# Attention scores at contraction depth 64, router logits by column groups, and one weight product in plain float32

## What was changed

Scores: q and k each have a high and a low part of depth 64, held twice, once in partitions 0 to 63 and once in 64 to 127; the first half of a tile's keys is taken by matmuls on the first set of partitions, the second half by matmuls on the other, three terms each (high with high, high with low, low with high), into two PSUM banks. Logits: four tiles of x are transposed into one buffer, four matmuls with 32 weight columns each write four partition groups of one bank (one for each quarter of the model dimension), and a small matmul sums the four groups and turns the result back. The product of w3 and w_out uses the loaded float32 tensors (w3 comes transposed from the host), so its splits and w3's transposes go. Eight tiles of x instead of four are loaded ahead, before the last pair, and the load of the first unit's second weight follows the stores of the product.

```diff
+KB = 3
...
-XB = 4
-WB = XB + 2
+XB = 8
+EARLY = 12
+WB = 6
+LG = 4
+NG = -(-TT // LG)
...
-            for par in range(2):
-                pair(ITS - 1, par, last=True)
             load_w34(ITS - 1)
-
+            pair(ITS - 1, 0, last=True)
             for i in range(2):
-                sp.wait_ge(x_stored[i], 48 * (ITS - 1))
+                sp.wait_ge(x_stored[i], 48 * EARLY // 2)
             for n in range(XB):
                 sp.dma_start(keep.x_in[n], x_dram[n * P:(n + 1) * P, :]).then_inc(keep.x_loaded[n], 16)
+            pair(ITS - 1, 1, last=True)
             store(ITS - 1, 1)
...
-                for half in range(2):
-                    a, b = half * KH, (half + 1) * KH
-                    if t < PACK:
-                        cols = slice(t // 2 * P, t // 2 * P + P)
-                        for r, kT in enumerate((k_hi, k_lo)):
-                            last = nc.tensor.matmul(slot(t)[:, half, :], q_st[par][:, t % 2, cols],
-                                                    kT[par][:, t % 2, a:b], start=(r == 0), stop=(r == 1))
-                    else:
-                        cols = slice(FULL * P, QW)
-                        for r, kT in enumerate((k_hi, k_lo)):
-                            nc.tensor.matmul(slot(t)[:, half, :], q_st[par][:, 0, cols], kT[par][:, 0, a:b],
-                                             start=(r == 0), stop=False)
-                        e = min(b, FULL * P)
-                        for r, kT in enumerate((k_hi, k_lo)):
-                            last = nc.tensor.matmul(slot(t)[:, half, 0:e - a], q_st[par][:, 1, cols],
-                                                    kT[par][:, 1, TAIL + a:TAIL + e], start=False, stop=(r == 1 and e == b))
-                            if e < b:
-                                last = nc.tensor.matmul(slot(t)[:, half, e - a:KH], q_st[par][:, 1, cols],
-                                                        kT[par][:, 1, 0:TAIL], start=False, stop=(r == 1))
+                if t < PACK:
+                    heads, cols = ((t % 2, t % 2),), slice(t // 2 * P, t // 2 * P + P)
+                else:
+                    heads, cols = ((0, 0), (1, 2)), slice(FULL * P, QW)
+                terms = [(h, kb, q, k) for h, kb in heads for q, k in ((q_hi, k_hi), (q_hi, k_lo), (q_lo, k_hi))]
+                for n, (h, kb, q, k) in enumerate(terms):
+                    for half in range(2):
+                        rows = slice(half * HD, (half + 1) * HD)
+                        last = nc.tensor.matmul(slot(t)[:, half, :], q[par][rows, h, cols], k[par][rows, kb, :],
+                                                start=(n == 0), stop=(n == len(terms) - 1))
                 last.then_inc(scores_done, 1)
...
-        MID = 4 * FC + 6
+        MID = 3 * FC + 5
...
-            for w_raw, w, sem in ((keep.w1_raw, w1, keep.w1_loaded), (keep.w2_raw, w2, keep.w2_loaded)):
+            def load_first(w_raw, w, sem):
                 e = sp.value_load(keep.unit_expert[0:1, 0:1], min_val=0, max_val=NE)
                 sp.dma_start(w_raw[:], w.rearrange("e (c p) n -> e p c n", p=P)[bass.ds(e, 1)].rearrange(
                     "a p c n -> p (a c) n")).then_inc(sem, 16)
+
+            load_first(keep.w1_raw, w1, keep.w1_loaded)
             for i in range(FC):
                 sp.wait_ge(w34_copied, i + 1)
                 sp.dma_start(w34_v[i], w34_sb[i % WB]).then_inc(w34_stored[i % WB], 16)
+            load_first(keep.w2_raw, w2, keep.w2_loaded)
+
+        X_BANK = (0, 1, 6)
+
+        def tiles_of(g):
+            return min(LG, TT - LG * g)
...
+            for c in range(DC):
+                src = ident[:, c * RW:c * RW + 2 * NE]
+                if c == 0:
+                    nc.gpsimd.tensor_copy(pick_sum[:], src).then_inc(sum_ready, 1)
+                else:
+                    pool.wait_ge(sum_ready, c)
+                    nc.gpsimd.tensor_tensor(pick_sum[:], pick_sum[:], src, ALU.add).then_inc(sum_ready, 1)
...
-            for c in range(FC):
-                pool.wait_ge(wo_hi_done, c + 1)
-                nc.gpsimd.tensor_tensor(wo_lo[:, c, :], wo_nat[:, c, :], as_f32(wo_hi[:, c, :]),
-                                        ALU.subtract).then_inc(wo_lo_done, 1)
-
...
-            def transpose_w3(n):
-
-                jc, i0 = n // 2, 4 * (n % 2)
-                if n >= 2:
-                    pe.wait_ge(w3_lo, n - 1)
-                for a in range(4):
-                    last = nc.tensor.transpose(ps[:, 6 + n % 2, a * P:(a + 1) * P],
-                                               w3_nat[:, i0 + a, jc * P:(jc + 1) * P], ident[:])
-                last.then_inc(w3T_done, 1)
+            def copied(n):
+                return (xT_odd if n % 2 else xT_even), n // 2 + 1
 
             def transpose_x(n):
                 pe.wait_ge(x_loaded[n % XB], 16 * (n // XB) + 16)
-                if n >= 2:
-                    pe.wait_ge(xT_copied, n - 1)
+                if n >= len(X_BANK):
+                    pe.wait_ge(*copied(n - len(X_BANK)))
                 for c in range(DC):
-                    last = nc.tensor.transpose(ps[:, n % 2, c * P:(c + 1) * P], x_in[n % XB][:, c * P:(c + 1) * P], ident[:])
+                    last = nc.tensor.transpose(ps[:, X_BANK[n % len(X_BANK)], c * P:(c + 1) * P],
+                                               x_in[n % XB][:, c * P:(c + 1) * P], ident[:])
                 last.then_inc(xT_done, 1)
 
-            def logits(n):
-                pe.wait_ge(xT_copied, n + 1)
-                if n >= 2:
-                    pe.wait_ge(logit_copied, n - 1)
+            def logit_parts(g):
+                n = tiles_of(g)
+                for t in range(LG * g + n - 2, LG * g + n):
+                    pe.wait_ge(*copied(t))
+                if g >= 2:
+                    pe.wait_ge(part_copied, g - 1)
                 for c in range(DC):
-                    last = nc.tensor.matmul(ps[:, 2 + n % 2, 0:LW], xT[n % 2][:, c, :], wr[:, c, :],
-                                            start=(c == 0), stop=(c == DC - 1))
+                    last = nc.tensor.matmul(ps[c * RW:(c + 1) * RW, (3, 7)[g % 2], 0:n * P], wr[:, c, :],
+                                            xT[g % 2][:, c, 0:n * P], start=True, stop=True)
+                last.then_inc(part_done, 1)
+
+            def logit_sums(g):
+                if g == 0:
+                    pe.wait_ge(sum_ready, DC)
+                pe.wait_ge(part_copied, g + 1)
+                for i in range(tiles_of(g)):
+                    last = nc.tensor.matmul(logit[:, LG * g + i, :], part_sb[g % 2][:, i * P:(i + 1) * P], pick_sum[:],
+                                            start=True, stop=True)
                 last.then_inc(logit_done, 1)
-
-
 
             for n in range(TT):
                 transpose_x(n)
-                if n < NT3:
-                    transpose_w3(n)
-                if n >= 1:
-                    logits(n - 1)
-            logits(TT - 1)
+                g, i = n // LG - 1, n % LG
+                if i == 0 and g >= 0:
+                    logit_parts(g)
+                if i == 1 and g == NG - 2:
+                    logit_parts(g + 1)
+                if i == 1 and g >= 0:
+                    logit_sums(g)
+            logit_sums(NG - 1)
 
             def product(i, jc):
 
-                if (i, jc) == (0, 0):
-                    pe.wait_ge(wo_lo_done, FC)
-                    pe.wait_ge(w3_lo, NT3)
                 if i >= 2 and jc == 0:
                     pe.wait_ge(w34_copied, i - 1)
-                for r, (a, b) in enumerate(((w3T_hi, wo_hi), (w3T_hi, wo_lo), (w3T_lo, wo_hi))):
-                    last = nc.tensor.matmul(ps[:, 4 + i % 2, :], a[:, jc, i * P:(i + 1) * P], b[:, jc, :],
-                                            start=(jc == 0 and r == 0), stop=(jc == FC - 1 and r == 2))
+                last = nc.tensor.matmul(ps[:, 4 + i % 2, :], w3T_raw[:, jc, i * P:(i + 1) * P], wo_nat[:, jc, :],
+                                        start=(jc == 0), stop=(jc == FC - 1))
                 if jc == FC - 1:
                     last.then_inc(w34_done, 1)
...
+            def part_copy(g):
+                cols = slice(0, tiles_of(g) * P)
+                act.wait_ge(part_done, g + 1)
+                if g >= 2:
+                    act.wait_ge(logit_done, g - 1)
+                nc.scalar.activation(part_sb[g % 2][:, cols], ps[:, (3, 7)[g % 2], cols], ACT.Copy).then_inc(part_copied, 1)
+
+            for n in range(1, TT, 2):
+                g = n // LG
                 act.wait_ge(xT_done, n + 1)
-                if n >= 2:
-                    act.wait_ge(logit_done, n - 1)
-                nc.scalar.activation(xT[n % 2], ps[:, n % 2, :].rearrange("p (c t) -> p c t", c=DC), ACT.Copy).then_inc(xT_copied, 1)
-                if n < NT3:
-                    jc, i0 = n // 2, 4 * (n % 2)
-                    act.wait_ge(w3T_done, n + 1)
```

(142 more changed lines are left out.)

## What the kernel has to compute

```python
# attention: batch 4, heads 8, sequence 576, head size 64
scores = scale * np.matmul(q, k.transpose(0, 1, 3, 2))
thresh = np.max(scores, axis=-1, keepdims=True) - tau
scores = np.where(scores >= thresh, scores, -1000000000.0)
attn = softmax(scores)                       # rows, 1e-9 in the denominator
x = (attn @ v) laid out as (2304, 512)
# mixture of experts, 8 experts of 512 -> 1024 -> 512
noisy_logits = x @ w_gate + np.log1p(np.exp(x @ w_noise)) * noise
top2 = ...                                   # two largest per token, softmax of the two
x = sum over the two experts of top2_w * (np.maximum(x @ w1[e], 0.0) @ w2[e])
# gated layer
h = (x @ w1) * (x @ w2) @ w3
return h @ w_out                             # w3: 1024x1024, w_out: 1024x512
```

## Baseline

| | before |
|---|---|
| time, median of three | 1211.52 us |
| the profiled execution | 1210.36 us, span 1208.6 us |
| TensorE (PE) busy over the span | 1163.4 us, 96% |
| VectorE (DVE), ScalarE (ACT), GpSimd (POOL) busy | 38%, 41%, 39% |
| attention, 17.8 to 317.8 us: PE, DVE, ACT busy | 294.99, 229.18, 207.87 us of 300 |
| product and routing decisions, 352.5 to 421.3 us: PE busy | 58.54 us of 68.80 |
| dense part, 421.3 us to the end: PE busy | 771.56 us of 787.30 |

### Its profile

How to read it: one execution, slowest core, us unless ns; L and a number is a source line. 1 busy time by engine, 2 the same in 40 slices (tenths; PEclk the granted TensorE clock), 3 DMA queues, 4 the chain that set the end, 5 groups by cost and what they waited for, 6 DMA issues and landing times.

```text
span 1208.6 us, 20525 instructions
## 1 busy us (share of the span) xinstructions
PE 1163.4 (96%) x6960; PEld 999.7 (83%) x6960; DVE 462.9 (38%) x1006; ACT 496.7 (41%) x951; POOL 467.3 (39%) x544
## 2 busy tenths in 40 slices
PE   5999999999899799999999999999959999999998
PEld 4677677676697598989898998989859999898997
DVE  6777777777356421212121211212123131231211
ACT  4677676766551242334333333333342122231211
POOL 4766667664120244546464645555441000000000
PEclk9999999999999899999999999999979999999999
DMA  5332433421423534333333242324230201112000
GB/s 176 107 129 99 140 120 130 140 84 51 131 73 122 200 121 167 101 131 113 117 116 130 100 141 87 138 95 129 95 121 1 79 12 67 41 37 78 9 18 27
DMA packets 57234, 120.11 MB, mean 99 GB/s; under 512 B 10032, under 2 KB 18224, under 8 KB 57200
## 3 DMA queue, kind: packets, MB, share of 16 engines
q1 hardware_dynamic: 50400, 97.64, 23.7%
q0 software_dynamic: 6800, 22.03, 5.6%
HBM read 97.89 MB, written 21.76 MB: 99 GB/s over the span
## 4 chain that ended last, share of the span: by engine, by line
PE 64%; DVE 1%; DMA 1%; ACT 0%; issue 0%; SPq 0%; POOLq 0%; DVEq 0%; ACTq 0%
PE ps L1189 18%; PE ps L1201 18%; PE ps L1237 17%; PE ps L1251 8%; PE ps L1169 2%; PE ps L1212 1%; DMA k_w_raw<-y_scratch 0%; DVE e_w_lo L1368 0%; DMA y_scratch<-e_y_sb,e_dest 0%; DVE e_xT_lo L1362 0%; DVE k_w_raw L1389 0%; DVE e_xT_lo L1395 0%; SPq L1086 0%; ACT e_w_hi L1265 0%; ACT k_w_raw L1311 0%
## 5 line engine op out<-in xcount | busy, mean ns | idle before, releaser
L1120 POOL TENSOR_TENSOR e_w_lo<-k_w_raw,e_w_hi 128x512 fp32r<-128x512 f32 (+1 forms) x97 | 160.2, 1667 | 70.3 <-ACT e_w_hi L1265 69.4
L1189 PE MATMUL ps<-e_xT_hi,e_w_hi 128*128 128x312 f32 x512 | 157.8, 308 | 0.2 <-issue 0.2
L1189 PE MATMUL ps<-e_xT_lo,e_w_hi 128*128 128x312 f32 x512 | 157.4, 307 | 0.0
L1189 PE MATMUL ps<-e_xT_hi,e_w_lo 128*128 128x312 f32 x512 | 157.3, 307 | 0.0
L1377 DVE SCALAR_TENSOR_TENSOR e_hT_lo<-ps,e_hT_hi 128x312 fp32r<-128x312 f32 x128 | 61.8, 483 | 195.9 <-ACT e_hT_hi L1286 195.9
L504 DVE TENSOR_REDUCE neg_max<-ps 128x1 f32<-128x576 f32 x144 | 109.0, 757 | 63.6 <-PE ps L330 59.3
L1237 PE MATMUL ps<-e_xT_hi,e_w_hi 128*128 128x384 f32 x384 | 129.2, 337 | 1.6 <-DVE e_xT_lo L1395 1.6
L1237 PE MATMUL ps<-e_xT_hi,e_w_lo 128*128 128x384 f32 x384 | 129.0, 336 | 0.0
L1237 PE MATMUL ps<-e_xT_lo,e_w_hi 128*128 128x384 f32 x384 | 129.0, 336 | 0.0
L1201 PE MATMUL ps<-e_w_hi,e_hT_hi 128*128 128x512 f32 (+1 forms) x320 | 128.5, 402 | 0.0
L1201 PE MATMUL ps<-e_w_hi,e_hT_lo 128*128 128x512 f32 (+1 forms) x320 | 125.2, 391 | 0.0
(11 more groups left out here) (206 smaller groups left out, 2326.7 us busy)
## 6 DMA issues: line engine op xcount, KB each, us to landing
k_w_raw<-in_moe_w SPq DMA_DIRECT2D x18, 2048.0 KB, 8.4
a_q_raw<-in_q SPq DMA_DIRECT2D x15, 640.0 KB, 4.5
a_k_raw<-in_k SPq DMA_DIRECT2D x15, 576.0 KB, 5.6
k_w_raw<-y_scratch SPq DMA_DIRECT2D x10, 768.0 KB, 5.5
v_sb<-in_v SPq DMA_DIRECT2D x16, 352.0 KB, 2.8
k_raw<-x_scratch SPq DMA_DIRECT2D x18, 256.0 KB, 2.7
out<-e_x_rows SPq DMA_DIRECT2D x18, 256.0 KB, 2.0
x_scratch<-e_x_rows SPq DMA_DIRECT2D x16, 256.0 KB, 2.3
```

Source lines behind the costliest of these rows:

```text
L1120: nc.gpsimd.tensor_tensor(lo[:, c, :], raw[:, c, :], as_f32(hi[:, c, :]), ALU.subtract).then_inc(lo_sem, 1)
L1189: last = nc.tensor.matmul(ps[:, 2 * (f % 2) + half, 0:HALF], w[:, c, f * P:(f + 1) * P], x[:, c, cols], start=(c == 0 and r == 0), stop=(c ...
```

## Timing with the edit

Slower: a run takes 0.89% more time than it did.

The changed kernel takes 1221.72 us (median of four runs, 1220.07 to 1222.56) against 1211.57 us before, measured beside it: a ratio of 1.0089, 95% interval 1.0076 to 1.0102. It is slower by about 10 us; the forecast was 12 us faster.

What follows compares the result with a forecast made beforehand. TensorE was taken to set the time where the change acts (in attention busy 295 of 300 us). Scores -12, logits -15 and product +15 us sum to -12 us: 1199 us, range 1178 to 1232.

Steps and rivals of the forecast that it cites:

- The product, forecast +15 us: Product of w3 and w_out, before the dense block: longer float32 steps +11 us, some 4 us more idle at routing decisions.
- The scores, forecast -12 us: Attention scores: row halves side by side save 22 us over 16 pairs; array-shape changes take some 10 us back.
- new changes of array shape: Attention: scores to v products costs 0.22 us where 0.135 would do; the like at new changes costs some 10 us.
- the rival, weight loads one after another: Attention scores: six matmuls take 0.68 us instead of 0.54, attention grows some 25 us, time 1225 us; chance of slower 0.29.
- The logits, forecast -15 us: Logits: 281 records take 34.7 us, 0.114 us each; about 150 remain, some longer, with later x loads: about 19 us.

## Looking back

### Why the prediction was wrong

The kernel became slower because of the product of w3 and w_out in plain float32, while the two parts that were to pay for it, the scores and the logits, paid 5 us instead of the 27 us forecast. The product's stretch grew from 54.7 to 72.9 us, and with the product alone put back into three fp32r passes the kernel took 1207.98 us, 0.9981 of the time before.

**The product, forecast +15 us: right in size, in part by luck.** The forecast was 11 us for the longer steps and 4 us for the routing decisions, which fewer steps cover. A float32 step costs 0.858 us (thirteen steps in 11.16 us) where three fp32r passes cost 0.683 us, so 64 steps add 11.2 us. PE waited 6.62 us for the routing decisions instead of 1.37, so 5.3 us more: by the forecast's own figures the work behind the ranks shrank from 14 steps of 0.68 us to 4.3 us, which is 5.3 us and not 4. Behind that wait the clock stood at 0.54 for 5 us, which the forecast left out. Together the stretch grew by 18.3 us, of which the change of blocks gave 3.7 back, also left out, so +14.6 us: the omissions nearly cancel. The number format is the larger part, 11.2 us; the order of the steps cost some 7 us, and that part could be had back. With eight of the steps moved into the wait, and float32 kept, the stretch took 65.6 us and the kernel was level with the one before (1.0005, 0.9996 to 1.0015).

**The scores, forecast -12 us: wrong, measured -1.6 us for the loop of 16 pairs.** The reasoning was: the two row halves run side by side, a pair of heads saves 1.35 us of streaming, and new changes of array shape take some 10 us back. The first part is true: two matmuls of depth 64 start together every 0.13 to 0.14 us, and the rival, weight loads one after another, did not occur. (That rival's 1225 us lies near the measured time by chance; its 25 us more in attention, with the other two parts as forecast, would have made 1236 us.) The rest is told apart by four kernels. A pair takes 18.09 us as changed, 17.76 us with the products with v spread over the tile steps as before, 17.81 us with full-depth matmuls in place of the depth-64 pairs, and 17.11 us with both; before the change it took 18.19.

Two steps failed. The array shape was priced at some 10 us, 0.6 us a pair; of PE's own busy time it takes 0.9 us a pair, so that of the 1.28 us that shorter streaming saves (18.10 us busy before, 16.82 with both edits) a good two thirds go back. And waits were put at nothing. The change also moved the pieces of the products with v from seven of a pair's nine tile steps into four, in lines that the diff leaves out, and the forecast never looked at it. PE's idle time in a pair rose from 0.09 to 0.42 us, and with the pieces spread it was 0.02. In three steps of a pair the scores waited for ScalarE's copy of transposed probabilities, which now came straight behind an exponent: they began 0.8 us after the transposes and not 0.53. The bunching costs 18.09 - 17.76 = 0.33 us a pair, 5.3 us in all. What is left is 0.10 us a pair; as the first pair also ended 0.7 us later in the profiled execution, the part before the logits became 0.9 us shorter.

The Trainium skill's page "TensorEngine Tiling (Array Packing)", section Key Properties, says that different tiles work in parallel and that changing the tiling mode drains the engine. The traces agree with the first (a pair of matmuls every 0.13 to 0.14 us) and are in line with the second where PE has nothing else to wait for (0.59 us instead of 0.42 from four transposes to the scores); in the five steps of a pair that wait for ScalarE's copy no run shows it.

**The logits, forecast -15 us: wrong, measured -4.1 us.** The count was right, 148 records instead of 280. The step that failed is that they would run at the price of a dense stream, 0.114 us a record with something added for the longer ones. Three of the five groups of tiles end with small sum matmuls that wait 1.2 us for ScalarE to copy their parts. In all PE was idle for 5.0 of 27.9 us, and its clock, 0.95 before, averaged 0.82, with transposes at 0.22 us instead of 0.11 behind some of the waits. With the sums two tiles later, and nothing else altered, the stretch took 22.3 us and the kernel 1.0032 of the time before instead of 1.0089. The rest above the forecast 19 us lies mainly at the start, at a clock of 0.50 for 5.3 us. Besides, the 34.7 us from which the forecast subtracted contain a wait of 2.7 us ahead of the first transpose, which no record of the logits fills and which the change left as it was.

In sum -0.9, -4.1, +18.3 and -3.7 us make +9.6 us; the spans of the profiled executions differ by 9.7 us and the medians by 10.2.

### What to carry to other kernels

When work that filled a wait changes its length, count anew how much of it stands inside the wait: here one number in the order of the steps gave back 7 us of the product's stretch. A saving of streaming on TensorE has to be counted together with the changes of array shape on both sides of it, and with where the neighbouring pieces stand: once TensorE's work is shorter, a copy on another engine can hold it. Fewer records in a stage are worth little if its groups then end in short waits: put the dependent matmul later, behind work that is ready.

### What the runs showed of the hardware

Entering depth-64 matmuls from four transposes cost 0.17 us more than entering full-depth ones (0.59 against 0.42 us), in the four tile steps of a pair in which no tail is copied; in the other five they mostly began 0.53 us after the transposes in both shapes, with spread pieces. Leaving depth-64 matmuls for transposes took 0.22 us, where the stream alone takes 0.13. Four entries and two exits make some 0.9 us a pair, which is the difference of PE's busy time (17.74 against 16.82 us); the pair itself differed by 0.65 us, as PE's idle time went the other way.

A wait of 1.37 us left the granted clock at 1.00 in the kernel before; behind one of 6.6 us it was 0.54 for the next 5.2 us, that is almost all of them at the 1.2 GHz level. In the logits, with three waits of 1.2 us and more, stretches stood at 0.57 and 0.67; with waits of 0.3 to 0.4 us in their place the same records ran at 1.00 once the start was over.

Four float32 matmuls of 512 columns, each with 32 weight columns in its own group, took 1.0 us together in the changed kernel (from 323.99 to 324.99 us), where one full-width matmul of that length takes 0.858 us in a stream.
